# Attention with every transpose and matmul padded to the full 128 by 128 array

**Profiler page.** How to read it: one execution, slowest core, us unless ns; L and a number is a source line. 1 busy time by engine, 2 the same in 40 slices (tenths; PEclk the granted TensorE clock), 3 DMA queues, 4 the chain that set the end, 5 groups by cost and what they waited for, 6 DMA issues and landing times.

```text
span 1090.4 us, 21199 instructions
## 1 busy us (share of the span) xinstructions
PE 1043.0 (96%) x7040; PEld 918.3 (84%) x7040; DVE 664.1 (61%) x1324; ACT 571.1 (52%) x1344; POOL 313.7 (29%) x317
## 2 busy tenths in 40 slices
PE   5999999999999998999999999999999999999997
PEld 4666666666677776999999999888999999999997
DVE  5878888888888887886777766456212222221220
ACT  3878888888889987454444434353211211221120
POOL 5666677777765650300000000144000000000000
PEclk9989999999999999999999999999999999999999
DMA  3212222222111110300000000031000000000000
GB/s 87 53 24 56 69 64 53 53 53 53 34 40 44 34 23 7 104 2 0 0 0 0 0 0 0 1 115 59 1 22 1 23 22 0 22 22 0 22 22 22
DMA packets 70078, 32.90 MB, mean 30 GB/s; under 512 B 62496, under 2 KB 63392, under 8 KB 70048
## 3 DMA queue, kind: packets, MB, share of 16 engines
q1 hardware_dynamic: 69760, 32.20, 11.2%
q10 hardware_dynamic: 288, 0.33, 0.1%
HBM read 27.79 MB, written 4.72 MB: 30 GB/s over the span
## 4 chain that ended last, share of the span: by engine, by line
PE 82%; ACT 7%; issue 5%; DVE 4%; ACTq 0%; DMA 0%; SPq 0%; DVEq 0%
PE psum L561 18%; PE psum L562 18%; PE psum L563 18%; PE psum L532 7%; PE psum L546 7%; PE psum L512 5%; PE psum L552 4%; ACT probs L758 3%; PE psum L494 2%; ACT pT_hi L771 2%; PE psum L500 1%; DVE rsums L999 1%; PE psum L651 1%; PE psum L727 1%; DVE pT_lo L993 1%
## 5 line engine op out<-in xcount | busy, mean ns | idle before, releaser
L934 ACT ACTIVATE h_hi<-psum 128x288 fp32r<-128x288 f32 x96 | 39.5, 411 | 245.8 <-PE psum L563 245.8
L532 PE MATMUL psum<-ident,probs 128*128 128x128 f32 (+1 forms) x800 | 148.9, 279 | 20.0 <-ACT pT_hi L771 10.9
L532 PEld LDWEIGHTS psum<-ident,probs 128*128 128x128 f32 (+1 forms) x800 | 100.6, 141 | 62.3 <-issue 28.8
L976 DVE TENSOR_REDUCE neg_max<-psum 128x1 f32<-128x576 f32 (+1 forms) x160 | 120.1, 751 | 14.8 <-PE psum L512 13.8
L758 ACT ACTIVATE probs<-psum,neg_max 128x576 f32<-128x576 f32 (+1 forms) x160 | 118.5, 740 | 4.2 <-DVE neg_max L976 3.3
L1177 DVE SCALAR_TENSOR_TENSOR h_lo<-psum,h_hi 128x288 fp32r<-128x288 f32 x96 | 43.9, 457 | 125.8 <-ACT h_hi L934 125.8
L561 PE MATMUL psum<-u_hi,wc_hi 128*128 128x288 f32 x384 | 114.3, 298 | 0.2 <-DVEq L1171 0.2
L561 PE MATMUL psum<-h_hi,wc_hi 128*128 128x288 f32 x384 | 113.7, 296 | 0.0
L562 PE MATMUL psum<-u_lo,wc_hi 128*128 128x288 f32 x384 | 113.3, 295 | 0.0
L562 PE MATMUL psum<-h_lo,wc_hi 128*128 128x288 f32 x384 | 113.3, 295 | 0.0
L563 PE MATMUL psum<-h_hi,wc_lo 128*128 128x288 f32 x384 | 112.9, 294 | 0.0
(11 more groups left out here) (134 smaller groups left out, 2901.8 us busy)
## 6 DMA issues: line engine op xcount, KB each, us to landing
stage_w<-in_moe_w_ch_dram SPq DMA_DIRECT2D x8, 768.0 KB, 4.3
out_dram<-stage_out SPq DMA_DIRECT2D x8, 576.0 KB, 3.7
raw_q<-in_q_dram SPq DMA_DIRECT2D x32, 128.0 KB, 2.2
raw_k<-in_k_dram SPq DMA_DIRECT2D x32, 128.0 KB, 2.4
raw_v<-in_v_dram SPq DMA_DIRECT2D x32, 128.0 KB, 2.2
stage_w<-in_moe_w_k_dram SPq DMA_DIRECT2D x4, 512.0 KB, 3.7
stage_w<-in_moe_w_v_dram SPq DMA_DIRECT2D x4, 512.0 KB, 3.6
raw_v<-in_v_dram SPq DMA_DIRECT2D x64, 16.0 KB, 2.1
```

Source lines behind the costliest of these rows:

```text
L532: ins = t.transpose(bank[:, at:at + m], probs[i][0:m, tile, at_key:at_key + P], ident[0:m, 0:m])
L934: a.activation(h2_hi[:, f, :], psum[:, f % 4, 0:HALF], ACT.Relu).then_inc(h2_hi_ready, 1)
L976: d_.tensor_reduce(neg_max[0:m, at:at + 1], score_banks[at][0:m, :, 0:HALF], AX.XY, ALU.max, negate=True).then_inc(maxed, 1)
```

**Starting point.**

| | before |
|---|---|
| time, median of 3 | 1086.86 us (1085.04 to 1087.96) |
| profiled execution | 1090.4 us span |
| TensorE (PE) busy | 1043.0 us, 96% |
| weight loads (PEld) busy | 918.3 us, 84% |
| VectorE (DVE) busy | 664.1 us, 61% |
| ScalarE (ACT) busy | 571.1 us, 52% |
| GpSimd (POOL) busy | 313.7 us, 29% |
| PE transposes of probabilities, L532, x800 | 148.9 us, 279 ns each |
| PE unsplit value matmuls, L546, x256 | 83.8 us, 430 ns each |
| granted TensorE clock, mean | 0.993 of full |

**Computes.**

```python
# q, k, v: (4, 8, 576, 64)
q_rot, k_rot = (rotate(q), rotate(k))
scores = (1.0 / np.sqrt(D)) * np.matmul(q_rot, k_rot.transpose(0, 1, 3, 2))
scores = scores - np.max(scores, axis=-1, keepdims=True)
attn = np.exp(scores)
attn = attn / (np.sum(attn, axis=-1, keepdims=True) + 1e-09)
attn_out = np.matmul(attn, v)                      # (4, 8, 576, 64)
x = attn_out.transpose(0, 2, 1, 3).reshape(4, 576, 512)
# gated mixer: relu(xk @ w_k)**2 @ w_v, times sigmoid(xr @ w_r)
# second mixer: over tokens (576 -> 256 -> 576), then over channels (512 -> 1536 -> 512)
```

**Modification.** The rows 64 to 127 of the tail tile of the probabilities, the columns 64 to 127 of the raw values, and the last 64 columns of the transposed queries are set to zero once at the start. The tail's transposes then take a 128 by 128 tile, the tail's scores a 128-column weight, and the unsplit value matmuls a 128-column weight whose upper half adds zeros to the upper half of the output. The three small statistics tensors are laid in one, so that the rest fits.

```diff
--- before.py
+++ after.py
@@ -146,15 +146,15 @@
         pT_lo = [r(f"pT_lo{s}", [P, FULL - len(WHOLE_KEYS[s]), n], F32R) for s, (_, _, n) in enumerate(SPAN)]
         pT_whole = [r(f"pT_whole{s}", [P, len(WHOLE_KEYS[s]), n]) for s, (_, _, n) in enumerate(SPAN)]
         v_pair = [r(f"v_pair{i}", [P, NT, P], F32R) for i in range(2)]
-        raw_v = [r(f"raw_v{i}", [P, NT, D]) for i in range(2)]
-        neg_max = r("neg_max", [P, 2])
-        sums = r("sums", [P, 2, NT])
-        rsums = r("rsums", [P, 2, NT])
+        raw_v = [r(f"raw_v{i}", [P, NT, P]) for i in range(2)]
+        row_stats = r("row_stats", [P, 2 + 4 * NT])
+        neg_max = row_stats[:, 0:2]
+        sums, rsums = (row_stats[:, 2 + 2 * NT * n:2 + 2 * NT * (n + 1)].rearrange("p (i t) -> p i t", i=2) for n in range(2))
         o_lo = r("o_lo", [P, SPAN[1][2]])
         WEIGHING_END = r.at - base
 
 
-        qT = [r(f"qT{i}", [P, S], F32R) for i in range(2)]
+        qT = [r(f"qT{i}", [P, NT * P], F32R) for i in range(2)]
         kT_hi = [r(f"kT_hi{i}", [P, S], F32R) for i in range(2)]
         kT_lo = [r(f"kT_lo{i}", [P, S], F32R) for i in range(2)]
         raw_q = [r(f"raw_q{i}", [P, NT, D]) for i in range(2)]
@@ -342,9 +342,9 @@
                     sp.dma_start(raw[0:TAIL, FULL, :], src[bass.ds(head, 1), FULL * P:S, :].rearrange("o p d -> p (o d)")).then_inc(qk_in[i], 16)
 
             def load_v(head, i):
-                sp.dma_start(raw_v[i][:, 0:FULL, :], v_d[bass.ds(head, 1), 0:FULL * P, :].rearrange("o (t p) d -> p (o t) d", p=P)).then_inc(v_in[i], 16)
+                sp.dma_start(raw_v[i][:, 0:FULL, 0:D], v_d[bass.ds(head, 1), 0:FULL * P, :].rearrange("o (t p) d -> p (o t) d", p=P)).then_inc(v_in[i], 16)
                 for at in (0, TAIL):
-                    sp.dma_start(raw_v[i][at:at + TAIL, FULL, :], v_d[bass.ds(head, 1), FULL * P:S, :].rearrange("o p d -> p (o d)")).then_inc(v_in[i], 16)
+                    sp.dma_start(raw_v[i][at:at + TAIL, FULL, 0:D], v_d[bass.ds(head, 1), FULL * P:S, :].rearrange("o p d -> p (o d)")).then_inc(v_in[i], 16)
 
             def load_w1(w, it, first, tiles, again=True):
 
@@ -434,7 +434,7 @@
 
             def split_v(it, i, kk):
                 pool.wait_ge(v_hi_ready, upto(it, kk, 1, 1))
-                g.tensor_tensor(v_pair[i][:, :, D:P], raw_v[i][:, :, :], v_pair[i][:, :, 0:D], ALU.subtract).then_inc(v_lo_ready, 1)
+                g.tensor_tensor(v_pair[i][:, :, D:P], raw_v[i][:, :, 0:D], v_pair[i][:, :, 0:D], ALU.subtract).then_inc(v_lo_ready, 1)
 
             def w1_at(it):
                 return bass.ds(it * UNIT, UNIT)
@@ -502,14 +502,13 @@
 
             def score(it, i, kk, tile, first):
 
-                m = P if tile < FULL else TAIL
                 pe.wait_ge(prep_lo, upto(it, kk, PREP, PREP))
                 if not (first and tile < 2):
                     pe.wait_ge(expd, upto(it, kk, NT, tile - 1))
                 bank = score_banks[(NT * kk + tile) % 2]
                 for x in range(2):
                     for n, keys in enumerate((kT_hi[i], kT_lo[i])):
-                        ins = t.matmul(bank[0:m, x, 0:HALF], qT[i][:, tile * P:tile * P + m],
+                        ins = t.matmul(bank[:, x, 0:HALF], qT[i][:, tile * P:(tile + 1) * P],
                                        keys[:, x * HALF:(x + 1) * HALF], start=(n == 0), stop=(n == 1))
                 ins.then_inc(scored, 1)
 
@@ -527,9 +526,8 @@
 
                     at_key = min(j * P, S - P)
                     for tile in range(lo, hi):
-                        m = P if tile < FULL else TAIL
                         at = a * width + (tile - lo) * P
-                        ins = t.transpose(bank[:, at:at + m], probs[i][0:m, tile, at_key:at_key + P], ident[0:m, 0:m])
+                        ins = t.transpose(bank[:, at:at + P], probs[i][:, tile, at_key:at_key + P], ident[:, :])
                 ins.then_inc(turned, 1)
 
             def weigh(it, i, kk, n, first):
@@ -543,7 +541,7 @@
                         pe.wait_ge(span_out, upto(it, kk, 2, s))
                 for j in keys:
                     if n in WHOLE:
-                        ins = t.matmul(o_bank[0:D, 0:width], raw_v[i][:, j, :], pT_whole[s][:, place(s, j), :], start=False, stop=False)
+                        ins = t.matmul(o_bank[:, 0:width], raw_v[i][:, j, :], pT_whole[s][:, place(s, j), :], start=False, stop=False)
                         continue
 
                     at = place(s, j)
@@ -785,7 +783,7 @@
                 act.wait_ge(v_in[i], it * 48 + 48)
                 if not first:
                     act.wait_ge(summed, upto(it, kk, 2, -2))
-                a.activation(v_pair[i][:, :, 0:D], raw_v[i][:, :, :], ACT.Copy).then_inc(v_hi_ready, 1)
+                a.activation(v_pair[i][:, :, 0:D], raw_v[i][:, :, 0:D], ACT.Copy).then_inc(v_hi_ready, 1)
 
             def mix2(b, half, m, after=True):
 
@@ -1064,6 +1062,9 @@
 
                 d_.memset(raw_q[i][TAIL:P, FULL, :], 0.0)
                 d_.memset(raw_k[i][TAIL:P, FULL, :], 0.0)
+                d_.memset(raw_v[i][:, :, D:P], 0.0)
+                d_.memset(qT[i][:, S:NT * P].bitcast(F32), 0.0)
+                d_.memset(probs[i][TAIL:P, FULL, :], 0.0)
 
             d_.memset(xT[:, :].rearrange("p (n c) -> p n c", c=COLS)[:, :, 0:1], 0.0).then_inc(zeros_ready, 1)
```

**Outcome.** The kernel now needs 2.7% less time.

| | before | after |
|---|---|---|
| time, median of 4 | 1085.95 us (1084.04 to 1087.96) | 1056.19 us (1054.06 to 1058.53) |
| ratio | | 0.9732 (0.9707 to 0.9756) |
| profiled execution | 1090.4 us | 1056.7 us |
| first matmul of the first mixer starts at | 431.1 us | 402.2 us |
| one quiet head (mean of eight, after the first mixer's weights are in) | 12.39 us | 11.28 us |

A head's time is taken from one start of the transposed query tail (L500) to the next; a quiet head is one of the last eight, while GpSimd no longer splits weights. Of the 33.7 us between the two profiled executions, 28.9 lie in attention. The rest, 4.8 us, lies where the diff does nothing: in the first mixer. The profiled execution of the kernel before is a little longer than the four that were timed, with 10.2 us at half clock early in attention; the medians differ by 29.8 us.

The account below looks back on a forecast made before the run. TensorE was taken to bound attention, busy 12.13 of 12.35 us a head; transposes 0.9 and values 0.2 made 1.1 us a head, cut to 0.65 by ScalarE, 21 us over 32 heads: 1066 us, range 1052 to 1079.

Parts of the forecast that it names:

- The main cause: TensorE in attention: each change of array form is read as a drain, from 0.17 and 0.20 us idle around the 64-row transpose.
- The term for the transposes: Tail's transposes, padded: three take 0.33 us instead of 0.51, 0.18 saved in five units, 0.9 us a head.
- The term for the values: Half-wide value matmuls, padded: same columns stream, one drain fewer; 0.1 us in two or three places, 0.2 a head.
- The limit of the other engines: Attention: ScalarE has only 1.25 us idle a period, part of it hand-off latency; 0.65 of 1.1 us a head kept.
- something else takes over as the limit: Attention: once TensorE loses 1.1 us a head, ScalarE, with 1.25 us idle in a period, becomes the limit.
- Nothing for the scores: Tail's scores: they follow a half-wide matmul and have the same columns to stream, so padding gains nothing.
- Outside attention nothing changes: Rest of the kernel, the first mixer included: no change in time was expected.
- The other side: Attention: gaps come from data type or wide value loads; drains stay, wider operands add 0.05 us each, about 1092; slower 0.03.

**Why the prediction was right in direction and range, and too small in size.**

The forecast was 1066 us (1052 to 1079), 21 us less; measured were 1056.2, 30 less. Of the 33.7 us between the two profiled executions, 28.9 are in attention: 1.11 us off each quiet head (one of the last eight, after the first mixer's weights are in) and 0.79 off each of heads 2 to 21, while these weights are loaded and split. The rest lies in the first mixer, which the diff doesn't touch.

**The main cause was named rightly: TensorE loses time at each change between a 128-wide and a 64-wide fp32 operand.** Before, the load of the 64-row transpose started 0.17 us late and the next load 0.20 us after it; with everything 128 wide these gaps are gone. From one full transpose to the next start it is 0.11 us, into the narrow one 0.20 and out of it 0.20 again, so each change cost 0.09. With the transposes padded alone, a quiet head fell from 12.39 to 11.37 us and the kernel took 1074.0 us, 14 less than the kernel before beside it (1088.3). The narrow operands aren't slow in themselves: inside a group of value matmuls of 256 columns one start follows the other after 0.22 us, narrow or wide, and only the first and last step differ. Padding the same operands to 96 instead of 128 took 1056.9 us, so what counts is not the number 128. The Trainium skill, TensorEngine Tiling, section Key Properties, says that "Changing tiling mode (not just tile) drains the TensorE"; the rows agree for fp32 operands. For the fp32r weights of the scores no gap was seen at 64 columns.

**The term for the transposes was nearly right.** Predicted: 0.9 us a head; measured with them alone: 1.02.

**The term for the values was too small.** Predicted: 0.1 us in each of two or three places, 0.2 us in all, since the same columns stream. With only the values padded a quiet head fell by 0.54 us. In that trace the four instructions of 256 columns and the matmul behind them took 1.09 us instead of 1.23, and the stretch from the first pair of 320 columns to the second matmul of the tail's scores 1.54 instead of 1.92. A drain was counted once for each group, but the loads behind each group waited too: 0.4 to 0.5 us of "issue" ahead of three loads a head, gone with wide values.

**The limit of the other engines was put too low; this is the step that failed.** The prediction let only 0.65 us of 1.1 a head through, since ScalarE had 1.25 us of idle time, part of it taken for latency that stays. The busy times that it read don't tell what an idle time waits for. This one waited for TensorE, two waits of up to 0.5 us a head, which vanished. With the transposes padded alone, 1.02 us a head already came through; with all, 1.11, and ScalarE's idle time fell to 0.27 us.

**That something else takes over as the limit was right, but it is VectorE rather than ScalarE.** Alone, transposes and values bring 1.02 and 0.54 us, together 1.11 and not 1.56. In quiet heads of the kernels with one part alone TensorE makes up 70 and 73% of the chain of work that ended last; in the changed kernel VectorE makes up 58% of it and ScalarE 8%.

**Nothing for the scores** was right: with them put back the kernel took 1056.5 us.

**"Outside attention nothing changes" was wrong.** Six of the first mixer's eight chunks of 240 matmuls, whose instructions are the same, fell from 32.27 to 31.73 us each. With 0.3 us of the second that makes 3.5 us; another 1.3 us lie in the first chunk. The larger `raw_v` moves the mixer's tiles by 2496 bytes a partition. With only that many unused bytes added to the kernel before, a chunk took 31.73 us, the mixer 3.6 us less and the kernel 2.7 us less (0.9975, 0.9957 to 0.9994). By what mechanism is open: with the transposes padded alone and the data in the old place, a chunk took 32.00 us.

**A cost was missed that hides part of the gain.** While the first mixer's weights are split, a 2.4 us subtraction of GpSimd stops VectorE's three-element addition until it ends, ScalarE and TensorE wait behind that, and in some cases the granted clock then drops to about half for a while. How long the stop is depends on when the two meet, and a faster TensorE shifts that: 1.2 to 1.8 us before (but for one of 0.25), up to 2.1 with the values alone, up to 2.4 with the transposes alone and with the whole change. With the values alone, 34.1 us of attention ran at half clock, 24 more than before; an estimate from that, half of the 24, is a loss of up to 12 us. So the values alone were worth nothing (1.0001, 0.9978 to 1.0023), and both parts alone sum to 14 us where all together bring 30. With that subtraction cut in four the values alone were worth 19.7 us (1062.8 against 1082.5) and the whole change 35.5 (1047.0 against 1082.5). The whole change had only 10.2 us at half clock. TensorE itself mostly stood a little less in it, 1.58 to 1.61 us in seven of ten places (one followed by half clock), against 1.68 to 1.89 in seven places with the values alone (six followed); that this is the reason wasn't tested.

The Trainium skill, SBUF — State Buffer, section "SBUF: two separate sides", says that the port pair which VectorE shares with GpSimd is an exclusive lock, held for a whole instruction by GpSimd or by a VectorE operation in a 2-port performance mode or, against a GpSimd operation that reads SBUF, with two SBUF inputs. The addition has one input, and no row shows its mode; that it ended each time just after the subtraction agrees.

**Part of the closeness is luck.** The forecast had neither the 3.5 us or so that the first mixer's faster pace gave nor the 5 us or so that the stops took (30 against 35.5), and the two partly cancel.

**The other side**, that the gaps belong to the data type and the wider operands only cost, is refuted by the transposes alone: fp32 in both forms, and the gap went with the form. The data type has a share all the same, since narrow fp32r weights made no gap. The 1092 us given for this side don't follow from its own price: 0.05 us for each of five transposes, 32 times, are 8 us and 1095, before any value load.

**What to carry to other kernels.**

Where narrow and full fp32 operands alternate on TensorE, look at the weight loads for short idle times put down to "issue" at each change of form; padding a 64-row or 64-column remainder with zeros, to 96 or 128, can be faster than computing less. Before calling another engine the next limit, look at what its idle time waits for: waits for the engine that is being relieved vanish with it. When a part that shortens its engine's work doesn't shorten the kernel, look for a long GpSimd instruction that stops VectorE, and cut it before judging the part.

**What was not expected of the hardware.**

- The narrow fp32r weights of the tail's scores (128 by 64) cost nothing measurable (1056.5 against 1056.2 us), while the values' narrow fp32 weights, also 128 by 64, cost about 0.5 us a head in three groups.
- VectorE's one-input addition on 3 elements, 0.16 us elsewhere, took up to 2.34 us while GpSimd ran one instruction of 2.4 us, and 0.29 us (0.76 at most) when the same work was four instructions. The reciprocal on the same tile never took over 0.18 us, also where it ran beside that subtraction.
- After standing for 1.7 us in a busy stretch, TensorE was granted about half of its clock (0.52 over 2.5 us, from 1.4 us after it went on); with that subtraction cut in four, this kernel's attention had no half-clock time at all. Not every such stop has this behind it: in the changed kernel VectorE was stopped ten times for 1.76 us and more, and attention had three spells at half clock, 10.2 us in all.
- The pace of matmuls that never wait, 288 columns at the full clock, changed by 1.7% (32.27 to 31.73 us for 240 of them) when only unused bytes were put ahead of tiles in SBUF, their moving operands among them. With nothing moved a third pace, 32.00 us, was seen.
